# Attention, expert layer and dense layer on one core: where VectorE writes the low half of the turned rows

### Which function is being tuned?

```python
def _moe_ref(x, w_gate, w_noise, noise, w1, w2):      # x 1536x512, 8 experts, w1 512x1024, w2 1024x512
    ...
    for e in range(E):
        for k in range(2):
            mask = top2[:, k] == e
            ...
            h = np.maximum(x[mask] @ w1[e], 0.0)
            out[mask] += top2_w[mask, k, None] * (h @ w2[e])
    return out

def reference(**kwargs):
    attn_out = _attn_ref(...)                         # q, k, v: 2x8x768x64
    x = attn_out.transpose(0, 2, 1, 3).reshape(B * S, H * D)
    x = _moe_ref(x=x, ...)
    return _moe2_ref(x=x, ...)                        # (h * sigmoid(h)) @ w_out, h = x @ w_in
```

### Which lines change?

In VectorE's part of a slot, `copy_xT_lo(s + 2, parity)` moves from the end (behind measuring the next weights, measuring the output, the unscale factors and the low halves of the next weights) to right behind `hidden(s, parity)`. No operation is added or left out.

```diff
@@ -1300,6 +1300,7 @@
                 phase = entry(dve, T_PHASE, s)
                 with dve.If(phase == 2):
                     hidden(s, parity)
+                    copy_xT_lo(s + 2, parity)
                     e = entry(dve, T_EXPERT, s, E - 1)
                     first = entry(dve, T_FIRST, s)
                     last = entry(dve, T_LAST, s)
@@ -1315,7 +1316,6 @@
                         split_lo(0, e + 1, other)
                     with dve.If(last == 1):
                         split_lo(1, e + 1, other)
-                    copy_xT_lo(s + 2, parity)
                 if not (isinstance(s, int) and s == 0):
                     with dve.If(phase == 1):
                         measure_y(s - 1)
```

### What did one profiled run look like?

One profiled execution on the slowest core, in us unless ns is written; L12 is line 12 of the kernel. 1 busy time (PEld: TensorE's weight loads), 2 busy tenths in 40 slices (PEclk: granted clock), 3 DMA queues, 4 the chain that ended last, 5 costly groups with the idle time before them and its releaser, 6 DMA issues.

```text
span 842.1 us, 21308 instructions
## 1 busy us (share of the span) xinstructions
PE 737.7 (88%) x7578; PEld 560.9 (67%) x7579; DVE 505.2 (60%) x875; ACT 294.8 (35%) x528; POOL 88.8 (11%) x157
## 2 busy tenths in 40 slices
PE   3999999824698989899898989856999999999998
PEld 3888887724576667567667757625777777677775
DVE  1877468567658775838567496837666663333332
ACT  2554234313334432424344253314353533222221
POOL 3000000002101020101102010113221200000000
PEclk8999578956699999999999999997999999999999
DMA  9569300205515361434407143535211100000001
GB/s 169 150 124 315 63 1 1 76 1 185 177 55 169 124 230 45 142 136 138 161 31 243 37 142 145 191 106 161 71 50 50 50 2 2 14 25 25 25 26 38
DMA packets 73515, 81.98 MB, mean 97 GB/s; under 512 B 42432, under 2 KB 48576, under 8 KB 73472
## 3 DMA queue, kind: packets, MB, share of 16 engines
q1 hardware_dynamic: 62432, 59.55, 23.3%
q0 software_dynamic: 4400, 14.42, 5.7%
q10 hardware_dynamic: 6640, 7.42, 2.5%
HBM read 65.91 MB, written 15.47 MB: 97 GB/s over the span
## 4 chain that ended last, share of the span: by engine, by line
PE 65%; DVE 12%; issue 9%; ACTq 3%; ACT 3%; DVEq 3%; DMA 2%; POOL 2%; POOLq 0%
PE TX_ps L712 4%; PE S_ps L712 4%; PE TX_ps L713 4%; PE TX_ps L714 4%; PE S_ps L713 4%; PE S_ps L714 4%; PE PT_ps L725 4%; PE PT_ps L727 4%; PE O_ps L727 4%; PE O_ps L725 4%; PE PT_ps L726 4%; PE O_ps L726 4%; DVE w_abs L1107 4%; DVE rings L1141 3%; PE S_ps L576 2%
## 5 line engine op out<-in xcount | busy, mean ns | idle before, releaser
L712 PE MATMUL S_ps<-turned_space,rings 128*128 128x128 f16 x832 | 146.7, 224 | 19.0 <-DVE turned_space L1282 13.4
L712 PE MATMUL TX_ps<-turned_space,rings 128*128 128x128 f16 x832 | 143.4, 221 | 19.5 <-issue 8.9
L713 PE MATMUL S_ps<-turned_space,rings 128*128 128x128 f16 x832 | 146.6, 224 | 0.0
L714 PE MATMUL S_ps<-turned_space,rings 128*128 128x128 f16 x832 | 146.5, 224 | 0.0
L713 PE MATMUL TX_ps<-turned_space,rings 128*128 128x128 f16 x832 | 143.3, 221 | 0.0
L714 PE MATMUL TX_ps<-turned_space,rings 128*128 128x128 f16 x832 | 143.2, 221 | 0.0
L884 ACT ACTIVATE rings<-stage,w_scale 128x1024 f32 (+1 forms) x80 | 85.6, 1137 | 63.8 <-DVE w_scale L1126 41.8
L712 PEld LDWEIGHTS S_ps<-turned_space,rings 128*128 128x128 f16 x832 | 83.5, 100 | 27.4 <-issue 23.7
L712 PEld LDWEIGHTS TX_ps<-turned_space,rings 128*128 128x128 f16 x832 | 82.3, 99 | 28.1 <-issue 20.6
L1141 DVE SCALAR_TENSOR_TENSOR rings<-stage,w_scale,rings 128x1024 f32 (+1 forms) x80 | 97.6, 1280 | 5.6 <-ACT rings L884 4.3
L1107 DVE TENSOR_REDUCE w_abs<-stage 128x1 f32<-128x4096 f32 x18 | 79.5, 4418 | 15.5 <-issue 15.4
(11 more groups left out here) (217 smaller groups left out, 1193.8 us busy)
## 6 DMA issues: line engine op xcount, KB each, us to landing
stage<-in_moe_w SPq DMA_DIRECT2D x16, 2048.0 KB, 9.4
y_sorted<-y_sb ACTq DMA_DIRECT2D x28, 256.0 KB
stage<-in_moe_w_in SPq DMA_DIRECT2D x2, 2048.0 KB, 9.3
stage<-in_moe_w_out SPq DMA_DIRECT2D x2, 2048.0 KB, 10.0
x2T<-in_q SPq DMA_DIRECT2D x16, 192.0 KB, 3.7
x2T<-in_k SPq DMA_DIRECT2D x16, 192.0 KB, 4.1
rings<-in_v SPq DMA_DIRECT2D x16, 192.0 KB, 4.2
x_rows<-x_sb SPq DMA_DIRECT2D x12, 256.0 KB, 3.4
```

Source lines behind the costliest of these rows:

```text
L712: pe.matmul(h, w_hi_c, xT[parity][:, c, :], start=(c == 0), stop=False)
L713: pe.matmul(h, w_hi_c, xT[parity][:, DC + c, :], start=False, stop=False)
L714: last = pe.matmul(h, w1_v2[:, ring, 1, c, f * P:(f + 1) * P], xT[parity][:, c, :], start=False, stop=(c == DC - 1))
```

### How fast was the old version?

| what | value |
|---|---|
| time, median of 3 runs | 839.66 us (839.04 to 844.65) |
| the profiled execution's own time, its span | 843.8 us, 842.1 us |
| granted clock of TensorE, mean over the span | 0.931 |
| TensorE busy | 737.7 us (88%) |
| VectorE busy | 505.2 us (60%) |
| ScalarE busy | 294.8 us (35%) |
| chain that ended last, by engine | PE 65%, DVE 12%, issue 9% |
| measuring the weights (L1107) | 18 times, 79.5 us, 4418 ns each |
| low halves of the weights (L1141) | 80 times, 97.6 us, 1280 ns each |

### What happened to the run time?

Faster: a run takes 1.6% less time than it did.

| kernel | median of the runs | runs |
|---|---|---|
| before | 839.77 us | 839.04 to 844.65 (4) |
| changed | 828.30 us | 824.60 to 830.74 (4) |

The ratio is 0.9843, with a 95% interval of 0.9814 to 0.9872: the changed kernel is 1.6% faster, some 11 to 13 us.

The account below looks back on a forecast made before the run. TensorE's waits for VectorE's late low-half copy in the expert stage were taken to cost time: 17.3 us less 8 x 0.46 leaves 13.6 us, two thirds kept, 9 us; forecast 831 us, likely between 824 and 839.

Parts of the forecast that it names:

- Which wait ends last: Expert stage: TensorE's up of slot s+2 waits for VectorE's late low-half copy, across two back-to-back measuring slots; 17.3 us together.
- What the next want is: After the early copy, TensorE next wants slot s+1's low hidden values, one up later: 5.5 us of cover, not put back.
- How much can go: Eight TensorE waits for the copy, 17.3 us, less 0.46 us start cost each: at most 13.6 us can go.
- The discount of a third: Some waits return as the VectorE and ScalarE chain binds elsewhere; two thirds of 13.6 us kept, 9 us.
- The way to the other side: Early copy waits for ScalarE's high half, about 2 us each, delaying measuring; 1 us at 8 matrices gives 848 us; slower 0.06.

### Why was the prediction right, and where its sum was off?

The prediction said 831 us (824 to 839) from 839.7 us, a gain of 9 us; measured were 828.30 us, a ratio of 0.9843 (0.9814 to 0.9872), a gain of 11 to 13 us.

**The main cause.** TensorE stood still because VectorE wrote the low half of the turned rows last in its slot, in the second of two slots in a row in which it also measures and splits a weight matrix. Moved ahead, the copy is in time: seven waits of 1.8 to 2.6 us, 15.4 us in all, shrank to 3.9 us, and the two stretches of low TensorE clock behind two of them (3.2 us) went with them. That the waits were VectorE's lateness was shown by runs. With the copy early in the 8 first slots of the experts alone the kernel took 827.39 us, all of the gain; with it early in the 20 other slots alone it took 846.98 us, and the kernel before 840.86 us beside both. With the copy in its old place, but only half of each matrix measured (2.3 instead of 4.4 us), it took 825.09 us, and then the new place brought nothing more (828.32 us).

**Which wait ends last: right.** The prediction said that the two long slots stand back to back and that VectorE falls behind there. In the trace before, the copy that let the up at 404.85 us start, written at 403.84 us, stood behind 12 us of measuring and splitting (391.43 to 403.84 us) in the second long slot. The Trainium skill, "PSUM — Partial Sum Buffer", section "Engine vs sequencer instructions", says that VectorE's queue is strictly first in, first out; the trace agrees: in the kernel before ScalarE had written the high half of one slot's rows at 340.1 us, and VectorE wrote the low half at 354.8 us, behind the measuring and splitting that its program has ahead of it.

**What the next want is: right.** It was said that behind an early copy TensorE next wants the low half of the hidden values one up (5.5 us) later, and that they aren't put back. In the runs with the early copy no wait that is put down to them was longer than 1.1 us, and waits of that length (1.09 us, at 343.12 and 442.57 us) are in the kernel before as well.

**How much can go: counted one wait too many.** The prediction took eight waits, 17.3 us, less 0.46 us that the start of an up costs each time in any case, and had 13.6 us. One of the eight (1.89 us) stands ahead of the first up, whose copy is written ahead of the slots and which the change doesn't touch; it was 1.92 us after. The 0.46 us were a little low: the seven starts that were left measured 0.42 to 0.82 us, 0.56 us on average. So 15.4 - 3.9 = 11.5 us went. The prediction's mean was taken over seven ups of which three had only 0.16 us ahead of them.

**The discount of a third: wrong.** It was taken because VectorE and ScalarE hardly get faster and their chain was expected to bind elsewhere once TensorE is ahead. It didn't: none of the seven waits came back, and VectorE itself stood idle for 27.5 us, in 17 times, until ScalarE had written the high half of the hidden values (195 to 545 us), so it catches up between the pairs of long slots. The run with half of each matrix measured and the changed order, with yet less on VectorE, was no faster (828.32 us).

**What was not in the sum: the clock.** Behind two of the waits (2.6 us each) the granted clock fell to 0.50, the lower of its two levels (1.2 GHz), for some 3 us, and the up behind took 1.6 us longer. In the profiled executions these 3.2 us went with the waits. Together, 11.5 + 3.2 = 14.7 us.

**The way to the other side: it exists, in one slot, and small.** The prediction named the early copy waiting for ScalarE's half of the turned rows (L936) and holding up measuring, at about 2 us each from two waits of 4.3 us in all. Those two, 0.79 and 3.48 us, stand ahead of the first slot, at copies that the change doesn't move. After the change VectorE's idle time until ScalarE's half was written is 11.4 us in 4 times:

```profile
  ACT turned_space L936: 11.4, 4
```

Two of the four are the old ones (0.74 and 4.51 us), and two are new, 4.55 us in slot 0 and 1.63 us in slot 2. The one that matters is in slot 0, where the rows of slot 2 are still being gathered. From the timeline of VectorE after:

```profile
209.63 0.75 DVE L1282 SCALAR_TENSOR_TENSOR turned_space<-S_ps,small,turned_space 128x512 f16<-128x512 f32 x1 [4.55 <-ACT turned_space L936]
211.82 4.42 DVE L1107 TENSOR_REDUCE w_abs<-stage 128x1 f32<-128x4096 f32 x1 [1.44 <-issue]
```

Measuring began 18.1 us behind the first up instead of 11.3 us. Behind the third up TensorE stood still for 1.58 us ahead of turning the rows of slot 4:

```profile
232.91 0.65 PE L689 MATMUL S_ps<-ident,rows 128*128 128x128 f32 x4 [1.58 <-issue]
```

The three kernels with the early copy in slot 0 all have this pause (1.58, 1.06 and 1.08 us), and the four without it don't. The fifth up came 58.05 us behind the first instead of 56.79 us. These 1.3 us are a net figure, rounded: 1.7 us more from the third up to the fourth, 0.3 us more in the first, and 0.8 us less in the second, where the clock rose earlier than in the kernel before. Then 14.7 - 1.3 = 13.4 us is what the expert layer lost in the traces (13.5 us). In the run with the copy between measuring and splitting, 824.94 us, slot 0 didn't wait and the same up came 55.69 us behind the first, 2.4 us earlier than after the change.

What held TensorE in this pause is open. It wasn't the gather of the rows that it turned there. GpSimd waits for that same gather ahead of its next one, and in the changed kernel that wait had ended at 222.20 us, over 10 us ahead of the turn:

```profile
222.20 1.17 POOL L490 COPY row_col<-slot_token 128x1 int32 x1 [2.76 <-DMA rows<-x_rows,row_col]
```

So the direction, the place and the mechanism of the gain held. The size was too careful by a third that never bound and by a clock that the sum left out. One wait that couldn't go, starts that were put a little low, and the loss in slot 0 worked the other way, so that the figure came within 3 us is in part errors that cancel.

### What carries over to other kernels?

On an engine that runs its program in order, put the small operation that another engine waits for ahead of the long ones whose results are wanted later; look for the wait at the place where the long slots come back to back, not at the average of the slots. It is enough that the result is in time: here the copy behind measuring and ahead of splitting did as well as the one at the front, and in the first slot it didn't make VectorE wait for an input that wasn't there yet. When waits of TensorE go, look at the granted clock of the stretches behind them as well, and compare stage by stage where single executions differ in a stage that nothing touched.

### What did the runs show of the hardware?

A short pause of TensorE sometimes costs more than itself. Of waits of nearly the same length, one was followed by a low clock and one was not: in the kernel before, 2.63 us at 307.08 us was not, and 2.61 us at 404.85 us was; in the kernel with the copy early in all but the first slots, 2.03 us at 356.16 us was not, and 2.09 us at 456.10 us was (11.98 and 13.59 us to the next up). In the latter kernel 2.30 us at 265.39 us was followed by a low clock, too, and 2.39 us at 545.98 us was not. In the kernel before, the drop came only once the matmuls had begun again:

```profile
404.97 0.22 PE L714 MATMUL S_ps<-turned_space,rings 128*128 128x128 f16 x1
405.03 0.22 PE L712 MATMUL S_ps<-turned_space,rings 128*128 128x128 f16 x1
405.08 0.27 PE L713 MATMUL S_ps<-turned_space,rings 128*128 128x128 f16 x1
...
405.36 0.31 PE L713 MATMUL S_ps<-turned_space,rings 128*128 128x128 f16 x1
405.47 0.31 PE L714 MATMUL S_ps<-turned_space,rings 128*128 128x128 f16 x1
```

The starts are 0.06 us apart and then 0.11 us. The Trainium skill, "TensorE: Matmul & The Clock Gate", section "Wait — 56ns, not 53.3ns?", gives 55.6 ns and 106.7 ns from start to start for matmuls of 128 columns at the upper and the lower clock; the rows agree.

So the price of a wait on TensorE wasn't proportional to its length here: 2.0 us more of waits in the kernel with the copy early in all but the first slots came with 6.2 us more time in ups at low clock.
